# Zero rows written in eight parts, one operand of a row sum moved into memory, half a weight split and half of the final gathers moved in a three-stage kernel

**Profile.** One profiled execution on the slowest core, in us unless ns is written; L12 is line 12 of the kernel. 1 busy time (PEld: TensorE's weight loads), 2 busy tenths in 40 slices (PEclk: granted clock), 3 DMA queues, 4 the chain that ended last, 5 costly groups with the idle time before them and its releaser, 6 DMA issues. The chain is left out here.

```text
span 1367.7 us, 19701 instructions
## 1 busy us (share of the span) xinstructions
PE 1179.4 (86%) x6228; PEld 1038.2 (76%) x6229; DVE 538.9 (39%) x1098; ACT 415.2 (30%) x848; POOL 599.8 (44%) x296
## 2 busy tenths in 40 slices
PE   5399999996999999999999999920599999999960
PEld 4388888886899999889999889710488888888850
DVE  6299999996322222222222222374011111111102
ACT  3288888885111111111111111120122222222212
POOL 4045554445622222222222200085678696996315
PEclk9699999999999999999999999965799999999985
DMA  6833333231301000010110000113434343443218
GB/s 179 262 82 85 85 80 84 68 80 48 115 31 32 31 31 32 31 31 31 31 33 0 0 1 1 61 62 133 162 114 167 104 165 115 154 169 100 77 40 259
DMA packets 56087, 115.07 MB, mean 84 GB/s; under 512 B 6640, under 2 KB 22768, under 8 KB 56048
## 3 DMA queue, kind: packets, MB, share of 16 engines
q1 hardware_dynamic: 40560, 65.27, 16.2%
q0 software_dynamic: 11456, 41.95, 9.2%
q10 hardware_dynamic: 4032, 7.34, 1.4%
HBM read 73.77 MB, written 27.00 MB: 74 GB/s over the span
## 5 line engine op out<-in xcount | busy, mean ns | idle before, releaser
L852 ACT ACTIVATE m_hh<-m_psH 128x384 fp32r<-128x384 f32 x128 | 63.0, 492 | 464.0 <-PE m_psH L813 464.0
L878 DVE SCALAR_TENSOR_TENSOR m_hl<-m_psH,m_hh 128x384 fp32r<-128x384 f32 x128 | 71.3, 558 | 205.6 <-ACT m_hh L852 205.5
L890 DVE SCALAR_TENSOR_TENSOR acc<-m_psY,gates,acc 128x512 f32<-128x512 f32 x84 | 63.1, 751 | 165.4 <-PE m_psY L828 165.4
L813 PE MATMUL m_psH<-xh,m_w1h 128*128 128x384 f32 x512 | 110.8, 338 | 7.4 <-PEq L89 4.5
L49 POOL TENSOR_TENSOR m_w1h<-m_w1raw,one 128x2048 fp32r<-128x2048 f32 x8 | 28.8, 3604 | 199.5 <-PE m_psH L813 199.5
L813 PE MATMUL m_psH<-xh,m_w1l 128*128 128x384 f32 x512 | 110.9, 339 | 0.0
L813 PE MATMUL m_psH<-xl,m_w1h 128*128 128x384 f32 x512 | 110.8, 339 | 0.0
L342 POOL TENSOR_TENSOR acc<-olow,rnorm 64x384 f32 (+1 forms) x32 | 32.5, 1016 | 172.9 <-DVE olow L648 172.9
L621 DVE TENSOR_REDUCE negmax<-psS 128x1 f32<-128x768 f32 x96 | 91.3, 951 | 36.1 <-PE psS L429 35.5
L828 PE MATMUL m_psY<-m_w2l,m_hh 128*128 128x512 f32 x384 | 105.2, 395 | 0.0
L828 PE MATMUL m_psY<-m_w2h,m_hl 128*128 128x512 f32 x384 | 105.2, 395 | 0.0
(11 more groups left out here) (218 smaller groups left out, 2360.6 us busy)
## 6 DMA issues: line engine op xcount, KB each, us to landing
m_raw<-in_moe_w POOLq DMA_DIRECT2D x28, 1024.0 KB, 5.6
sorted_x<-xl SPq DMA_DIRECT2D x1, 8192.0 KB, 26.8
m_w1raw<-in_moe_w SPq DMA_DIRECT2D x8, 1024.0 KB, 4.9
m_space<-in_moe_w SPq DMA_DIRECT2D x8, 1024.0 KB, 5.4
sl_xrow<-sorted_x SPq DMA_DIRECT2D x29, 256.0 KB, 2.7
sorted_y<-sl_y ACTq DMA_DIRECT2D x28, 256.0 KB, 2.0
k<-kN SPq DMA_DIRECT2D x32, 192.0 KB
m_raw<-in_moe_w SPq DMA_DIRECT2D x4, 1024.0 KB, 5.2
```

The costliest lines, as they stand in the source:

```text
L813: mm = pe.matmul(psH[fc % 2][:, 0:HALF], w[u][:, c, fc * P:(fc + 1) * P], x[:, b * KC + c, cols], start=n + c == 0, stop=n == 2 and c == K ...
L852: act.activation(hh[g % 2][:, fc, :], psH[fc % 2][:, 0:HALF], ACT.Relu).then_inc(h_hi, 1)
L878: dve.scalar_tensor_tensor(hl[g % 2][:, fc, :], psH[fc % 2][:, 0:HALF], 0.0, f(hh[g % 2][:, fc, :]), ALU.max, ALU.subtract).then_inc(h_lo, 1)
L890: dve.scalar_tensor_tensor(acc[:, T, :], psY[t][:], gates[:, bass.ds(T * E + e, 1)], acc[:, T, :], ALU.mult, ALU.add).then_inc(y_used, 1)
```

**Old kernel.**

| what | us |
| --- | --- |
| median of three runs | 1370.69 |
| the profiled execution, its time | 1369.35 |
| the profiled execution, its span | 1367.7 |
| TensorE busy in the span | 1179.4 (86%) |
| GpSimd busy in the span | 599.8 (44%) |
| VectorE busy in the span | 538.9 (39%) |

**Computes.**

```python
def _attn_ref(q, k, v, proj):            # (2, 8, 768, 64) each, proj (64, 6)
    ...                                  # bucket of a row: signs of row @ proj
    scores = np.where(mask, scale * q @ k.T, -1e9)
    scores = scores - np.max(scores, axis=-1, keepdims=True)
    attn = np.exp(scores)
    attn = attn / (np.sum(attn, axis=-1, keepdims=True) + 1e-09)
    return attn @ v

def _moe_ref(x, domain_probs, w1, w2):   # x (1536, 512), 4 experts, hidden 1024
    p = domain_probs / (domain_probs.sum(-1, keepdims=True) + 1e-09)
    for e in range(4):
        out += p[:, e:e + 1] * (np.maximum(x @ w1[e], 0.0) @ w2[e])

def _moe2_ref(x, w_gate, w_noise, noise, w1, w2):   # 8 experts, hidden 1024
    noisy = x @ w_gate + np.log1p(np.exp(x @ w_noise)) * noise
    top2 = ...                           # the two largest of each row
    top2_w = np.exp(top2_l - max); top2_w /= top2_w.sum(-1) + 1e-09
    for e in range(8):
        for k in range(2):
            mask = top2[:, k] == e
            out[mask] += top2_w[mask, k, None] * (np.maximum(x[mask] @ w1[e], 0.0) @ w2[e])
```

**Patch.** It does four things. The zeros go out in eight parts (seven for `sorted_y`), one at the end of every pair's list of transfers on the SyncE queue, and the waits count all parts. The addend 1e-9 of the row sum is read from a small tile, not given as a constant of the instruction. The last two of the four pieces of expert 0's weights (those of w2) are split by GpSimd behind the scatters. Each token's two places are sorted, so that all lower ones can be gathered once the slots ahead of the last expert's are written; the upper ones are gathered after the last slot. The two weights of a token are put in the same order by a few more VectorE operations behind the router's tables.

```diff
-N_CONST = 19
+N_CONST = 20
...
             sp.wait_ge(zero_ready, 1)
-            sp.dma_start(xs.rearrange("(p s) (a d) -> p (s a) d", p=P, a=2),
-                         zero.unsqueeze(1).to_broadcast([P, 2 * (SLOTS + 1), DM // 2])).then_inc(xs_cleared, 16)
-
-            sp.dma_start(ys[PAIRED:, :].rearrange("(p s) (a d) -> p (s a) d", p=P, a=2),
-                         zero.unsqueeze(1).to_broadcast([P, 2 * (SLOTS - SURE), DM // 2])
-                         ).then_inc(ys_cleared, 16)
+
+            cleared = xs.rearrange("(p s) (a d) -> p (s a) d", p=P, a=2)
+            per_pair = 2 * (SLOTS + 1) // PAIRS
+            beyond = ys[PAIRED:, :].rearrange("(p s) (a d) -> p (s a) d", p=P, a=2)
...
                         copy_k(j, prep_index(pr, j, 2, 3))
+                sp.dma_start(cleared[:, bass.ds(pr * per_pair, per_pair), :],
+                             zero.unsqueeze(1).to_broadcast([P, per_pair, DM // 2])).then_inc(xs_cleared, 16)
+                if not is_last(pr):
+                    sp.dma_start(beyond[:, bass.ds(pr * 2, 2), :],
+                                 zero.unsqueeze(1).to_broadcast([P, 2, DM // 2])).then_inc(ys_cleared, 16)
...
+            link(dve.memset(tiny[:], TINY))
...
-                dve.tensor_scalar(rsafe[:], rowsum[:, par * HT:(par + 1) * HT], TINY, None,
+                dve.tensor_scalar(rsafe[:], rowsum[:, par * HT:(par + 1) * HT], tiny[:, 0:1], None,
                                   ALU.add).then_inc(rsum_ready, 1)
...
             def fetch(pool):
 
+                before_last = pool.value_load(below[0:1, 0:1], min_val=TT, max_val=SLOTS)
                 final = pool.value_load(filled[0:1, 0:1], min_val=SURE - 1, max_val=SLOTS - 1)
-                pool.wait_ge(y_written, final * 16 + 16)
-                pool.tensor_tensor(gate[1][:], ratio[:], gate[0][:], ALU.mult).then_inc(gates_ready, 1)
-                pool.wait_ge(gates_ready, 1)
-                for t in range(TT):
-                    for i in range(2):
-                        c = i * TT + t
+                for i, written in enumerate((before_last * 16, final * 16 + 16)):
+                    pool.wait_ge(y_written, written)
+                    pool.tensor_tensor(weight[:, i, :], share[:, 0, i, :], share[:, 1, i, :],
+                                       ALU.add).then_inc(rows_written, 1)
+                    pool.wait_ge(rows_written, i + 1)
+                    for t in range(TT):
                         pool.indirect_dma_start(got(i, t), None, ys,
-                                                bass.IndirectOffsetOnAxis(ap=place[:, c:c + 1], axis=0)
+                                                bass.IndirectOffsetOnAxis(ap=level[:, i, t:t + 1], axis=0)
                                                 ).then_inc(fetched[t], 16)
...
-        for piece in range(4):
+        for piece in range(2):
             split_piece(pool, 0, 0, piece)
         pool.wait_ge(place_ready, 1)
...
+        dve.tensor_copy(below[:], end[c][0:1, E - 2:E - 1])
...
+        for i, op in enumerate((ALU.min, ALU.max)):
+            link(dve.tensor_tensor(s[1][:], placef[:, 0:TT], placef[:, TT:2 * TT], op))
+            link(dve.tensor_copy(level[:, i, :], s[1][:]))
...
         pool.wait_ge(tables_ready, 1)
-        load_piece(pool, pool.value_load(ends[0:1, 1, 1:2], min_val=0, max_val=E - 1), 0)
+        split_piece(pool, 0, 0, 2)
+        split_piece(pool, 0, 0, 3, (pool.value_load(ends[0:1, 1, 1:2], min_val=0, max_val=E - 1), 0))
         turn(1, 1)
```

More of the change, by code:

```diff
@@ L124, in attention @@
         cmp = sb("cmp", [P, 5])
+        tiny = sb("tiny", [P, 1])
         thr = sb("thr", [P, 1])
@@ L132, in attention @@
         psM = ps("psM", [P, 512])
+        assert SLOTS - SURE == PAIRS - 1
         proj_loaded = sem("proj_loaded")
@@ L293, in _ @@
             sp.dma_start(unit.w2raw[:], unit.w2v[0, 0]).then_inc(unit.w2_loaded, 16)
-            sp.wait_ge(xs_cleared, 16)
-            sp.wait_ge(ys_cleared, 16)
+            sp.wait_ge(xs_cleared, 16 * PAIRS)
+            sp.wait_ge(ys_cleared, 16 * (SLOTS - SURE))
         @block.gpsimd
@@ L675, in _ @@
             combine(4 * PAIRS - 1)
-            dve.wait_ge(xs_cleared, 16)
-            dve.wait_ge(ys_cleared, 16)
+            dve.wait_ge(xs_cleared, 16 * PAIRS)
+            dve.wait_ge(ys_cleared, 16 * (SLOTS - SURE))
             dve.wait_ge(x_split, 2 * PAIRS - 1)
@@ L927, in mixture @@
         filled = sb("filled", [1, 1], I32)
+        below = sb("below", [1, 1], I32)
+        share = sb("share", [P, 2, 2, TT])
         ratio = sb("ratio", [P, TT])
+        level = sb("level", [P, 2, TT], U32)
+        first = sb("first", [P, TT])
+        weight = sb("weight", [P, 2, TT])
         raw_loaded = [sem(f"raw_loaded{j}") for j in range(2)]
@@ L935, in mixture @@
         y_written = sem("y_written")
-        gates_ready = sem("gates_ready")
+        rows_written = sem("rows_written")
         fetched = [sem(f"fetched{t}") for t in range(TT)]
@@ L971, in mixture @@
             with ExitStack() as route_ctx:
-                route(nc, x, routing, ident, gate, ratio, place, table, ends, filled, xs, w_split,
+                route(nc, x, routing, ident, gate, ratio, place, level, first, share, table, ends, filled, below, xs, w_split,
                       tables_ready, scattered, load_piece, split_piece, route_ctx)
@@ L983, in fetch, with route @@
             def fetch(pool):
+                before_last = pool.value_load(below[0:1, 0:1], min_val=TT, max_val=SLOTS)
                 final = pool.value_load(filled[0:1, 0:1], min_val=SURE - 1, max_val=SLOTS - 1)
-                pool.wait_ge(y_written, final * 16 + 16)
-                pool.tensor_tensor(gate[1][:], ratio[:], gate[0][:], ALU.mult).then_inc(gates_ready, 1)
-                pool.wait_ge(gates_ready, 1)
-                for t in range(TT):
-                    for i in range(2):
-                        c = i * TT + t
+                for i, written in enumerate((before_last * 16, final * 16 + 16)):
[4 more added lines that the diff above has]
+                    for t in range(TT):
                         pool.indirect_dma_start(got(i, t), None, ys,
-                                                bass.IndirectOffsetOnAxis(ap=place[:, c:c + 1], axis=0)
+                                                bass.IndirectOffsetOnAxis(ap=level[:, i, t:t + 1], axis=0)
                                                 ).then_inc(fetched[t], 16)
             slots(nc, w1h, w1l, w2h, w2l, ident, table, ends, filled, xs, ys, w_split, tables_ready, scattered,
-                  y_written, load_piece, split_piece, fetch, got, gate, fetched, out, ctx)
-def route(nc, x, routing, ident, gate, ratio, place, table, ends, filled, xs, w_split,
+                  y_written, load_piece, split_piece, fetch, got, weight, fetched, out, ctx)
+def route(nc, x, routing, ident, gate, ratio, place, level, first, share, table, ends, filled, below, xs, w_split,
           tables_ready, scattered, load_piece, split_piece, ctx):
@@ L1268, in _ @@
         dve.tensor_copy(ends[:, 1, :], turn_of[1][0:1, :])
+        dve.tensor_copy(below[:], end[c][0:1, E - 2:E - 1])
         dve.tensor_scalar(filled[:], end[c][0:1, E - 1:E], 1.0, None, ALU.subtract)
         dve.tensor_scalar(ends[:, 0, :], turn_of[0][0:1, :], 1.0, None, ALU.add).then_inc(tables_ready, 1)
+        for i, op in enumerate((ALU.min, ALU.max)):
+            link(dve.tensor_tensor(s[1][:], placef[:, 0:TT], placef[:, TT:2 * TT], op))
+            link(dve.tensor_copy(level[:, i, :], s[1][:]))
+        link(dve.tensor_tensor(first[:], placef[:, 0:TT], placef[:, TT:2 * TT], ALU.is_lt))
         dve.wait_ge(e2_ready, 1)
@@ L1274, in _ @@
         link(dve.reciprocal(gate[0][:], s[1][:]))
+        link(dve.tensor_tensor(gate[1][:], ratio[:], gate[0][:], ALU.mult))
+        second = s[0]
+        link(dve.tensor_scalar(second[:], first[:], -1.0, 1.0, ALU.mult, ALU.add))
+        for i in range(2):
+            own, other = (first, second) if i == 0 else (second, first)
+            link(dve.tensor_tensor(share[:, 0, i, :], gate[0][:], own[:], ALU.mult))
+            link(dve.tensor_tensor(share[:, 1, i, :], gate[1][:], other[:], ALU.mult))
 def slots(nc, w1h, w1l, w2h, w2l, ident, table, ends, filled, xs, ys, w_split, tables_ready, scattered, y_written,
-          load_piece, split_piece, fetch, got, gate, fetched, out, ctx):
+          load_piece, split_piece, fetch, got, weight, fetched, out, ctx):
     E, FK = 8, F // P
@@ L1375, in _ @@
             act.wait_ge(fetched[t], 32)
-            act.activation(got(0, t), got(0, t), ACT.Copy, scale=gate[0][:, t:t + 1]).then_inc(scaled, 1)
+            act.activation(got(0, t), got(0, t), ACT.Copy, scale=weight[:, 0, t:t + 1]).then_inc(scaled, 1)
     @block.vector
@@ L1397, in _ @@
             dve.wait_ge(scaled, t + 1)
-            dve.scalar_tensor_tensor(got(1, t), got(1, t), gate[1][:, t:t + 1], got(0, t),
```

(1 more changed line is left out.)

**Forecast.** TensorE was taken to bound most of the span, the change acting where it waits. The terms 21 + 3 + 13 + 13 = 50 us took 1370.7 to 1320.7, likeliest 1320, range 1306 to 1336 us.

**Outcome.** The edit saved 3.8% of the run time.

Four runs of the changed kernel have a median of 1319.9 us (1315.97 to 1323.16), beside 1370.93 us for four runs of the kernel before. The ratio is 0.9619, with a 95% interval of 0.9596 to 0.9642.

What follows compares the result with a forecast made beforehand.

Steps and rivals of the forecast that it cites:

- The start: Near the start, TensorE's 22.6 us wait for the second head's sign bits nearly vanishes with zeros in eight parts: 21 us.
- The row sum: On VectorE's path to the inverse, an addend from memory keeps the operation from being held up: 3 us back.
- The router: Four small VectorE operations lose about 14 us once GpSimd's w2 split moves behind the scatters; 13 us counted.
- The strongest way to the other side: Late w2 split delays expert 1's weights and every later expert, say 7 us at each of seven turns: about 1371 us.
- The end: Twelve lower gathers, 15.5 us with idle time, move beside the last expert; 13 us counted, as output writes press remaining gathers.

**Why the prediction was right.**

The forecast was 1320 us, out of 21 us at the start, 3 at the row sum, 13 in the router and 13 at the end. The measured time is 1319.9 us. With one part taken back at a time the kernel took 21.1 us more (zeros whole), 15.2 us more (w2 split ahead of the scatters) and 14.5 us more (lower gathers behind the last slot), 50.8 in all beside the 51.0 by which the medians differ. By the ratios the three are 23.8, 16.7 and 18.1 us, each uncertain by about 4 us, 58.6 together beside 52.2 in all. So three separate waits outside TensorE's dense work were removed, and within that uncertainty they add up to the whole.

**The start: 21 us forecast, 21.1 measured.** The step was that a small transfer, the second head's sign bits, stands behind nearly 10 MB of zeros on SyncE's queue, and that sending the zeros in parts would free it. It held, and it is the largest single cause: TensorE's wait of 22.6 us for these bits is gone with the parts and back at 21.3 us with the zeros whole. What I had not seen is where the time is spent. Before the change the issue of the second zero transfer alone kept SyncE's queue for 21.56 us. The bits were issued at 47.97 us, 15.4 us later than in the changed kernel (32.62), and the first of their two issues took 4.75 us where it takes 0.79; in parts, an issue of zeros takes 0.4 to 1.2 us. With the zeros whole but one pair later, TensorE waited 23.5 us there: the parts matter, not only the place. Whether parts that are all sent near the start would do as well, or the bits on another queue, was not run. The parts cost nothing visible in the pairs: from TensorE's restart on the second head's scores to its last scores it took 258.0 us after (36.37 to 294.37) and 259.4 before (59.10 to 318.46).

**The row sum: 3 us forecast, none measured.** This step failed: I took it that reading the addend 1e-9 from memory could keep VectorE's addition, on the path to the inverse of the row sums, from being held up. The additions' median was 0.384 us before and after, the longest 3.70 and 3.69 us, and TensorE's wait for the inverse 5.6 us both times; with the constant put back alone the kernel took 1322.6 us in one run, within the changed kernel's spread (which is too wide to show 3 us; the wait in the traces does). In the trace of before the longest addition ran from 321.97 to 325.67 us, and GpSimd's split of the next weights from 321.13 to 325.63: it is the neighbour that holds it, and the neighbour stayed.

The Trainium skill ("SBUF — State Buffer", Who interferes with whom) says that a VectorE instruction in a two-port mode and a GpSimd instruction exclude each other for a whole instruction, that `tensor_scalar` can be in such a mode, and that a VectorE instruction with two inputs in SBUF contends with a GpSimd instruction that reads SBUF. This case agrees: on 128x96 the `tensor_scalar` took 4.54 us beside GpSimd's split and 0.21 without it, the `tensor_tensor` 2.75 and 0.26, and the reciprocal, with one input, 0.75 in both. The row sum's addition is such a `tensor_scalar`, and its longest instance was held alike with either operand.

**The router: 13 us forecast, 14.2 in the traces, 15.2 measured.** The step was that four small VectorE operations are long because GpSimd splits expert 0's w2 beside them, and that the split can wait until the scatters are issued. The mechanism was right, and the size a little low. The four held operations went from 14.95 to 0.89 us, and the first scatter came 38.3 us behind the router's start where it had been 52.5. The strongest way to the other side was that the late split of w2 would delay expert 1's weights and every later expert. It did not: the split of w2 was done at 953.1 us, 4.6 us before TensorE first used w2 at 957.7, and from the first scatter to the last slot written the slots took 394.9 us, beside 394.3 before.

**The end: 13 us forecast, 14.8 in the traces, 14.5 measured.** The step was that the twelve lower gathers, 15.5 us with the idle time around them, stand on the chain behind the last slot and can be issued before it. The mechanism was right again: they were issued over 32 us ahead of the last slot, and from there to the end it took 24.7 us where it had taken 39.6. I had taken off 2.5 us for the output's writes beside the remaining gathers; the last gather's landing grew only from 5.16 to 5.86 us.

**What the profile of one execution hid.** In the profiled execution of the changed kernel, the slowest of its four, the start gave only 17.7 us by the time the router began, because 6.4 us were given back between the end of attention and the router. That part of the program is the same in the kernel with only the gathers put back, whose router began at 858.0 us, 5.7 us sooner, and 23.4 us sooner than before the change. There TensorE waited 2.9 us for `m_hl` at the start of the dense stage, not 5.9. I read this as a difference between executions, not a price of the change, but no run isolated it: a wait of 5.7 to 5.9 us stands in three of the four traces with the zeros in parts and in one of the three with the zeros whole.

So the total was met in part because two errors cancelled: 3 us that never came, and 3.0 us (in the traces) to 3.7 us (by the medians) more than forecast from router and end. That surplus is no larger than the uncertainty of one such difference, so a time within 0.1 us of the forecast is luck.

**What to carry to other kernels.**

A bulk transfer that nobody waits for can still stop a kernel if small, urgent transfers are issued from the same queue behind it: cut it into parts that fit between their deadlines, and look at how long the queue's own issues take. When a short VectorE operation takes microseconds, compare its end with the end of the GpSimd operation beside it; if they coincide, move the GpSimd work, since changing the operand here changed nothing. Work at the end of a kernel that needs only most of the results can start when those are there, if its indices are sorted by when the data are ready.

**What the runs showed of the hardware.**

An issue on SyncE's queue took 0.6 to 0.7 us for the first large transfer (8 MB) and 20.8 to 21.6 us for the next (1.75 MB), in all three kernels that sent the zeros whole. I read it as the queue standing until the transfers ahead have drained far enough.

At the end of attention TensorE waits 3.4 us for the inverse, in all seven traces. How long its clock stays low after that differs. Ten microseconds from that restart (start and end, length, TensorE busy, granted clock, transfer share, GB/s), from the view by windows, in the changed kernel:

```profile
301.90:311.90 10.00, 8.37 (x32) 0.53 0.00 0
```

The same in the kernel with the lower gathers put back (this window opens 1.5 us ahead of its restart; one that opens with it has the same 6.51 us, at 0.85):

```profile
301.00:311.00 10.00, 6.51 (x32) 0.83 0.00 0
```

The same 32 products keep TensorE busy for 8.37 us at nearly the lower level (1.2 GHz) and 6.51 us mostly at the higher (2.4 GHz). What sets the clock's choice is not shown.

A race in the dense stage follows. In the three executions at 0.53 or 0.54 (the changed kernel, and those with w2 ahead or the constant put back) a small addition on VectorE started just behind a split of GpSimd's, 328.75 beside 328.66 us in the changed kernel; it was held for 4.5 us, the multiplication after it for 3.3, and TensorE waited 5.9 us. In three of the four executions at 0.83 to 0.86 (before, zeros whole, gathers put back) that addition took 0.47 to 0.49 us, the multiplication 4.4, and TensorE waited 2.9. In the fourth (zeros whole but one pair later) the clock was 0.83 as well, but the addition started at 352.69, behind a split of 352.44; it took 4.36 us, and TensorE waited 5.7. So the longer wait goes with the order of the two starts, and the clock alone does not decide that order. From the last pair of score products to the router it took 562.9 to 563.3 us where the addition was not held, 567.4 where it was held at the higher clock, and 569.1 to 569.3 where it was held at the lower one.
